# The square of the hidden slices moved from VectorE to ScalarE, with other single slices in block 0 and an earlier table read

### What is the reference?

```python
scores = np.where(is_sink | in_window, scale * q @ k.T, -1e9)      # B=4, H=8, S=768, D=64
a = softmax(scores); x = a @ v                                     # x: 3072 tokens x 512
h = np.maximum(x @ w_in, 0.0)                                      # w_in: 512 x 2048
x = h * h @ w_out                                                  # w_out: 2048 x 512
e = argmax(x @ w_gate)                                             # 8 experts, one per token
out = gate_w * eom[e] * (np.maximum(x @ w1[e], 0.0) @ w2[e])       # w1: 512 x 1024, w2: 1024 x 512
```

### What was edited?

The multiplication of `r` by itself on VectorE is taken out; ScalarE squares `r` a second time, in place, behind the square that writes `h2hi`, and raises the same semaphore. In block 0 the two iterations with one slice are the fourth and the seventh instead of the second and the third. SyncE reads the table of expert 0 after it has issued the pad row's store instead of after that store and the rows have landed.

```diff
@@ def hidden_steps(first):
-        return [(0, 1), (2,), (3,)] + [(j, j + 1) for j in range(4, NJ, 2)]
+        return [(0, 1), (2, 3), (4, 5), (6,), (7, 8), (9, 10), (11,), (12, 13), (14, 15)]
@@ sync
             sp.wait_ge(table_ready, 1)
             pad(sp, 0, pad_first)
+            n, first = expert_table(sp, 0)
             sp.wait_ge(pad_first, 16)
             sp.wait_ge(row_out, 16 * QB * NB)
@@ sync
-            n, first = expert_table(sp, 0)
             with sp.Fori(0, n) as i:
@@ scalar: hidden(t, j)
                 nc.scalar.activation(h2[0][:, j % 2, :], r[:, j % 2, :], ACT.Square).then_inc(h_hi, 1)
+                act.wait_ge(h_hi, k)
+                nc.scalar.activation(r[:, j % 2, :], r[:, j % 2, :], ACT.Square).then_inc(sq_done, 1)
@@ vector: hidden(t, j)
                 dve.wait_ge(h_hi, k)
-                dve.tensor_tensor(r[:, j % 2, :], r[:, j % 2, :], r[:, j % 2, :], ALU.mult).then_inc(sq_done, 1)
                 dve.wait_ge(sq_done, k)
                 dve.tensor_tensor(h2[1][:, j % 2, :], r[:, j % 2, :], h2[0][:, j % 2, :],
                                   ALU.subtract).then_inc(h_lo, 1)
```

### What does the profiler show before the change?

How to read it: one execution, slowest core, us unless ns; L and a number is a source line. 1 busy time by engine, 2 the same in 40 slices (tenths; PEclk the granted TensorE clock), 3 DMA queues, 4 the chain that set the end, 5 groups by cost and what they waited for, 6 DMA issues and landing times.

```text
span 1098.7 us, 18093 instructions
## 1 busy us (share of the span) xinstructions
PE 1077.3 (98%) x5820; PEld 934.6 (85%) x5821; DVE 688.2 (63%) x1608; ACT 546.3 (50%) x1304; POOL 284.4 (26%) x448
## 2 busy tenths in 40 slices
PE   7989999999999999999999999999999999999998
PEld 5879899999989889989989989987788887788886
DVE  5788877876877876787786763655646222834222
ACT  5667664655564665465556443443645222733222
POOL 4623232423332332242333230104122000310010
PEclk9999999999999999999999999999999999999999
DMA  8434212221312131222131104325765111821110
GB/s 207 127 127 156 71 49 67 83 66 45 92 56 65 55 95 45 75 73 66 45 104 44 50 30 172 113 70 204 259 229 191 47 39 41 287 85 39 48 36 32
DMA packets 43914, 103.94 MB, mean 95 GB/s; under 512 B 10303, under 2 KB 17343, under 8 KB 43841
## 3 DMA queue, kind: packets, MB, share of 16 engines
q1 hardware_dynamic: 29184, 52.38, 16.3%
q0 software_dynamic: 11632, 39.62, 9.9%
q10 hardware_dynamic: 3024, 11.01, 3.2%
HBM read 87.75 MB, written 16.29 MB: 95 GB/s over the span
## 4 chain that ended last, share of the span: by engine, by line
PE 91%; DVE 5%; ACT 1%; DMA 1%; issue 1%; SPq 0%; POOL 0%; DVEq 0%; ACTq 0%; POOLq 0%
PE triple L791 23%; PE triple L805 23%; PE triple L1006 14%; PE triple L983 13%; PE double L715 3%; PE triple L762 3%; PE double L993 2%; PE triple L750 2%; PE double L820 2%; PE triple L727 1%; PE triple L961 1%; PE triple L993 1%; PE double L813 1%; DVE wset L1327 1%; PE double L741 1%
## 5 line engine op out<-in xcount | busy, mean ns | idle before, releaser
L791 PE MATMUL triple<-xthi,wset 128*128 128x384 f32 x1024 | 289.5, 342 | 0.7 <-DVE xtlo L1415 0.5
L805 PE MATMUL triple<-wset,h2hi 128*128 128x512 f32 x768 | 249.0, 406 | 0.0
L791 PEld LDWEIGHTS triple<-xthi,wset 128*128 128x128 f32 x1024 | 188.2, 188 | 6.0 <-DVE xtlo L1415 3.3
L1006 PE MATMUL triple<-wset,eht 128*128 128x512 f32 x672 | 175.0, 402 | 0.0
L791 PE MATMUL triple<-xtlo,wset 128*128 128x384 f32 x512 | 173.2, 338 | 0.0
L983 PE MATMUL triple<-wset,ext 128*128 128x512 f32 x672 | 166.6, 397 | 0.0
L805 PEld LDWEIGHTS triple<-wset,h2hi 128*128 128x128 f32 x768 | 137.7, 190 | 22.9
L1134 ACT ACTIVATE r<-triple 128x384 f32<-128x384 f32 x128 | 62.3, 486 | 183.9 <-PE triple L791 183.7
L805 PE MATMUL triple<-wset,h2lo 128*128 128x512 f32 x384 | 152.2, 396 | 0.0
L983 PEld LDWEIGHTS triple<-wset,ext 128*128 128x128 f32 x672 | 124.1, 188 | 25.6
L1006 PEld LDWEIGHTS triple<-wset,eht 128*128 128x128 f32 x672 | 122.0, 189 | 25.3 <-issue 0.5
(11 more groups left out here) (194 smaller groups left out, 1628.6 us busy)
## 6 DMA issues: line engine op xcount, KB each, us to landing
raw_qk<-qk SPq DMA_DIRECT2D x55, 454.0 KB, 3.3
stage<-w_exp POOLq DMA_DIRECT2D x48, 512.0 KB, 5.6
xg<-expert_rows SPq DMA_DIRECT2D x29, 257.0 KB, 2.7
raw_v<-v SPq DMA_DIRECT2D x55, 128.0 KB, 2.3
mlp_stage<-w_mlp ACTq DMA_DIRECT2D x13, 512.0 KB, 4.0
stage<-w_exp SPq DMA_DIRECT2D x8, 512.0 KB, 6.6
stage<-w_exp ACTq DMA_DIRECT2D x8, 512.0 KB, 3.7
raw_vs<-vs SPq DMA_DIRECT2D x8, 256.0 KB, 3.0
```

The lines of the kernel that those rows point to most:

```text
L791: mm = pe.matmul(up[j % 2][:, 0:BT], w_in[:, a, j // 2, c, P * (j % 2):P * (j % 2) + P], xt[par][b][:, c, :], start=c == 0 and (a, b) == P ...
L805: mm = pe.matmul(acc[q][:, :], h2[a][:, j % 2, P * q:P * q + P], w_out[:, b, j, :], start=j == 0 and (a, b) == PASSES[0], stop=j == NJ - 1 ...
L1006: mm = pe.matmul(yps[:, :], eht[a][:, P * c:P * c + P], w2[par][:, b, c, :], start=c == 0 and (a, b) == PASSES[0], stop=c == FC - 1 and (a ...
```

### What were the times without the change?

| | before |
|---|---|
| median of 3 runs | 1102.84 us (1100.49 to 1104.69) |
| profiled execution, its own time | 1100.15 us |
| its span | 1098.7 us |
| PE busy | 1077.3 us (98%) |
| DVE busy | 688.2 us (63%) |
| ACT busy | 546.3 us (50%) |
| POOL busy | 284.4 us (26%) |

### What was expected?

TensorE was taken to bound the kernel from block 1 on, VectorE to set block 0's pace. The sum was 1102.8 + 14 - 3 - 1.3 = 1112.5 us, range 1104 to 1119 us.

### Did it help?

The kernel needs nearly the same time, 0.48% more.

Median 1107.04 us of 10 runs (1105.70 to 1111.91) against 1102.80 us of 10 runs of the kernel before. The ratio is 1.0048, 95% interval 1.0037 to 1.0059: slower by half a per cent. The interval holds 0.5%, so the time falls on the line between the prediction's "within 0.5%" and its "slower by over 0.5%". The profiled execution took 1107.23 us, with a span of 1105.7 us.

The account below looks back on a forecast made before the run.

Parts of the forecast that it names:

- within 0.5%: Case that the whole kernel's time stays within 0.5% of the kernel before; chance 0.2.
- slower by over 0.5%: Case that the whole kernel gets more than 0.5% slower than the kernel before; chance 0.74.
- the main term: Blocks 1 to 6: the added ScalarE square delays TensorE by 0.3 us in each of 46 units, about +14 us.
- that of block 0: Block 0: sixteen fewer VectorE multiplications and pairs in place of early single slices give back about 3 us.
- the stated range: Whole kernel: predicted time between 1104 and 1119 us.
- the table read: Reading the expert table earlier saves most of the 1.5 us wait for xg, about 1.3 us.
- The step that failed there: Blocks 1 to 6: idle 0.27 us absorbs part of the added square's delay; 0.3 us reaches TensorE per unit.
- The price of the pass itself: ScalarE's added square: a wait for the 0.53 us square before it, then 0.43 us; about 0.56 us with semaphore.
- so not all: Block 0: single slices now meet two weight pieces each, so not all the idle time comes back; no separate size.
- The way by which the time was to end near 1098 us: Score bank free in time because maximum and exponential move less than the added pass; no separate chance given.

### Why was the prediction half right?

The direction was right, and so was the mechanism of the main term; every term of the sum was mis-sized, and that of block 0 had the wrong sign. Forecast were 9.7 us more; measured were 4.2 us between the medians, 5.3 us by the ratio. That this lies inside the stated range is in part luck: the main term was 9.6 us too large, and block 0 and the table read came out 6.2 us above their forecast.

The main cause. ScalarE's second square stands ahead of the exponential whose end lets TensorE write the third score tile, in a stretch where TensorE hardly ever waits. Its own waits in blocks 1 to 6 before were 1.3 us:

```profile
PE triple L776 <- issue: 0.9, 5, 0.2
PE triple L776 <- ACT r L1134: 0.4, 1, 0.4
```

In blocks 1 to 6 this cost 4.4 us (528.6 against 524.2 us). With the square alone moved, and nothing else of the change, these blocks took 528.5 us; with it back on VectorE 524.1 us; and with the same ScalarE passes, but the square behind the exponentials and VectorE's low part behind the third tile's merge, 523.9 us. It is the place in the engine's order that costs, not ScalarE's load.

The step that failed there: 0.3 us in each of 46 iterations, 14 us. It was 0.10 us each, 4.4 us. The price of the pass itself was right: the copy of `pthi` starts 0.99 us behind the first square instead of 0.43, 0.56 us later, as forecast. Two pieces of slack were overlooked.

- Taking a gap in the listing for all of ScalarE's slack. The prediction set 0.27 us of idle time against the 0.56 us of the new pass. But the copy of `pthi` is listed at 0.47 us, while the next operation can start 0.37 us after it: in the kernel after it runs from 461.80 and the next starts at 462.17, in the kernel before from 455.76 and the next at 456.50, 0.74 us later. The room was 0.74 - 0.37 = 0.37 us, and the exponential came 0.18 us later, measured from the ReLU's start.
- Taking the start of a weight load for the start of the matmul. The load stood 0.05 us behind the exponential, and this was read as "no room". It starts some 0.2 us before its matmul: undelayed, in another iteration of the kernel before, the load is at 369.24 and the matmul at 369.47. Over the 46 places that lead was 0.22 us on average before the change and 0.01 us after it, and its loss cost 0.09 us each: the mean time from the third score tile's first matmul to the next one rose from 0.12 to 0.22 us. The loads now wait 14.0 us in all, and the blocks got 4.4 us longer. A stronger dose confirmed the slack: one pass more at the same place cost 0.56 us each, in full, so (25.9 - 4.4)/46 = 0.47 us had been free.

The Trainium skill bears on the second of these: "TensorE: Matmul & The Clock Gate", section "Architectural detail: the array is 16× 32×32, not 1× 128×128", says that TensorE's queue can pull weight loads ahead of matmuls that are under way. The trace agrees: the load at 369.24 starts together with a matmul of line 805 that is listed for 0.40 us, and 0.23 us ahead of its own.

Block 0: forecast was 3 us less; it came out 2.0 us longer (95.9 against 94.0 us). The step said that fewer multiplications on VectorE and pairs in place of the early single slices would remove TensorE's idle time. The first half is true but small: with the square alone moved block 0 took 93.1 us, 0.8 us less. The second half was wrong in sign: the new places cost 2.8 us on top of that (95.9 against 93.1), and two kernels that differ in the places alone, both with the square behind the exponentials, took 1102.4 and 1099.6 us. Windows over block 0 of the kernel before, of the one with the square alone moved and of the changed one (us, busy us of PE, PEld, DVE, ACT, POOL, then granted clock, DMA share, GB/s):

```profile
40.21:134.16 93.95, 88.50 (x486) 78.63 (x486) 79.34 (x164) 64.30 (x158) 33.03 (x64) 0.98 0.35 111
39.90:133.01 93.11, 88.03 (x486) 78.08 (x486) 70.82 (x148) 71.51 (x174) 29.72 (x64) 0.98 0.33 113
41.08:136.99 95.91, 86.71 (x485) 76.94 (x486) 70.75 (x148) 71.65 (x174) 29.73 (x64) 1.00 0.31 109
```

TensorE idles 5.4, 5.1 and 9.2 us: the new places add some 4 us of idle time, and the higher granted clock gives a part of it back. The weights' pieces are made in an order tied to the iterations; with pairs in the second and third iterations, TensorE's last product of each needs a piece that is made in that same iteration. And a short single-slice iteration, which carries two pieces, ends before VectorE has the next `kl`. TensorE's timeline in block 0 of the changed kernel shows both:

```profile
59.62 0.70 PE L805 MATMUL triple<-wset,h2hi 128*128 128x512 f32 x2 [1.04 <-DVE wset L1329]
72.35 0.70 PE L805 MATMUL triple<-wset,h2hi 128*128 128x512 f32 x2 [2.19 <-DVE wset L1329]
...
86.06 0.39 PE L715 MATMUL double<-qk 128*128 128x260 f32 x1 [2.03 <-DVE kl L1335]
...
116.28 0.33 PE L715 MATMUL double<-qk 128*128 128x132 f32 x1 [2.03 <-DVE kl L1335]
```

The prediction had seen that the singles now meet two pieces each, and took nothing more than "so not all" from it; these four waits are 7.3 us, where the kernel before waited 2.8 us for `kl` and not at all for `wset`.

The table read: forecast was 1.3 us less; the expert stage gained 0.1 us, too little to tell from none (368.2 to 368.9 us in all profiles). The read did its part: the wait for the gathered rows fell from 1.5 to 0.2 us, and the tile with it went from 14.27 to 12.64 us between slot transposes. The next two tiles gave most of it back, 12.95 and 13.65 us against 12.70 and 12.65 before. The timeline of the kernel after shows by which way:

```profile
768.37 0.54 POOL L372 DMA_DIRECT2D expert_rows<-pad_row  x1 [0.76 <-issue]
769.29 1.03 POOL L673 DMA_INDIRECT y<-yrow,out_idx  x1 [0.38 <-issue]
772.18 0.15 DVE L1663 CAST out_idx<-gi_cur 128x1 uint32<-128x1 f32 x1 [3.88 <-DMA y<-yrow,out_idx]
...
785.80 0.15 DVE L1663 CAST out_idx<-gi_cur 128x1 uint32<-128x1 f32 x1 [4.50 <-DMA y<-yrow,out_idx]
...
790.27 1.63 PE L1006 MATMUL triple<-wset,eht 128*128 128x512 f32 x6 [0.74 <-DVE eht L1547]
```

GpSimd writes seven pad rows before it stores the first result, VectorE waits for that store and for the next, and its low half comes 0.74 us late for TensorE. TensorE had reached the next tile earlier, and waited there for the chain that had not moved. That GpSimd's pad rows set this chain is read from the traces; no run changed them.

The way by which the time was to end near 1098 us, that the score bank comes free in time after all, came about for two thirds of the forecast delay. It did not win: the 4.4 us that remained would have used up the 4.3 us forecast from block 0 and the table read, and of these one came out 2.0 us the other way and the other near nothing.

### What carries over to other kernels?

Before moving a pass to an engine with idle time, find the place in that engine's order: what stands behind the pass, who waits for that, and with how much slack; the same passes cost 4.4 us ahead of an exponential and nothing behind it, once the work that reads them was moved back as well. Take slack from starts of neighbouring operations and from the matmul that needs the result, not from listed durations or from the weight load; a second pass at the same place measures it well. And when a pass is moved back in one engine's order, look at what stands behind its consumer on the next engine too: with the pass alone moved back, blocks 1 to 6 took 532.9 us, with its consumer as well 523.9 us. Before a stage is compared between two profiles, compare the granted clock in it.

### What did the runs show of the hardware that was not expected?

GpSimd got faster without any change to its work. Of one of its selects on `ptlo`, GpSimd's groups by line show before (busy us, mean ns, idle):

```profile
L566 POOL TENSOR_SCALAR_AFFINE_SELECT ptlo<-ptlo 128x384 fp32r<-128x384 f32 x55 | 45.5, 827 | 0.0
```

and after:

```profile
L566 POOL TENSOR_SCALAR_AFFINE_SELECT ptlo<-ptlo 128x384 fp32r<-128x384 f32 x55 | 28.4, 517 | 0.0
```

In block 4 of the kernel before, VectorE's subtraction for `h2lo` ran from 457.43 for 0.76 us and this select from 457.73 for 0.83 us; in the kernel after VectorE is done with it earlier, and the subtraction's mean fell from 645 to 569 ns. The Trainium skill, "SBUF — State Buffer", section "SBUF: two separate sides", says that GpSimd and a VectorE instruction with two inputs in SBUF take turns on a shared pair of ports, held for a whole instruction, where GpSimd reads SBUF. The numbers agree with that: where VectorE makes that subtraction behind the third tile's merge, the select before this one (line 564) falls too, from 722 to 554 ns on average. No run moved the subtraction alone.

TensorE's clock answered unequally to like waits. In block 0 with the square back on VectorE, a wait of 2.18 us ending at 72.44 lies in a window, 70 to 80 us, with a granted clock of 0.83 on average, so part of it at 1.2 GHz; in the changed kernel a wait of 2.19 us ending at 72.35 went with 1.00, all of it at 2.4 GHz. The kernel before had 0.83 in that window too, behind a wait of 2.21 us. What it is worth shows in block 0 with the square back on VectorE, in the order of the windows above:

```profile
41.46:142.37 100.91, 91.17 (x485) 81.05 (x486) 80.01 (x164) 64.09 (x158) 33.19 (x64) 0.95 0.31 103
```

It is 5.0 us longer than the changed kernel's, but TensorE idles only 0.5 us more; its busy time is 4.5 us longer, for the same matmuls. The ten times of that kernel fall in two groups with the clock that each run shows over its span: 1102.31 to 1106.36 us at 0.999 or more (six runs), 1107.67 to 1108.90 us at 0.997 or less (four). So it is mostly the clock, and not the engine that squares, that makes 7.0 us in this profile of the 2.0 us in the other.
